# Moving one copy and one sum across a step boundary, and regrouping block products, in an attention and two-layer kernel

### Which function is being tuned?

```python
mask = q_assign[:, :, :, None] == k_assign[:, :, None, :]
scores = np.where(mask, scale * np.matmul(q, k.transpose(0, 1, 3, 2)), -1000000000.0)
attn = np.exp(scores - np.max(scores, axis=-1, keepdims=True))
attn = attn / (np.sum(attn, axis=-1, keepdims=True) + 1e-09)
x = np.matmul(attn, v)            # then laid out as 1536 x 512
...
h = x @ w_in
g = np.maximum(h, 0.0) + np.log1p(np.exp(-np.abs(h)))   # layer 1
g = h * np.clip(h + 3.0, 0.0, 6.0) / 6.0                # layer 2
x = g @ w_out
```

### Which lines change?

In attention the two parts of a mask step on VectorE hold 2 and 4 tiles, where they held 4 and 2, and the signal on TensorE moves accordingly. In the dense stage the first high part of step 2's weights and the copy x1 of step 1 stand in ScalarE's program of step 0 between the tiles 1 and 2, and the sum U2 of step 1 stands in VectorE's program of step 0; one split of w_out moves behind the first tile in step 1. On TensorE the block products of step 1 and of layer 2's steps stand in other places: in layer 2 four products, six block products, three products, six block products.

```diff
--- before.py
+++ after.py
@@ -955,14 +955,17 @@
                     y_wide(e - 1, 3)
                 if step == 1 and e == 3:
                     output(2, NT - 1)
-                if k:
+                if k > 1:
                     x1_copy(k)
-                if 0 < k < LAST_STEP - 1:
+                if 1 < k < LAST_STEP - 1:
                     a_high(k + 1, 0)
                 if k:
                     hid_high(k - 1, 3)
+                if k > 1:
                     w_out_high(2 * k)
                 tile(k, 0)
+                if k == 1:
+                    w_out_high(2)
                 if k == 0:
                     o_copy(NH - 1, 1)
                 if 0 < k < LAST_STEP - 1:
@@ -973,6 +976,9 @@
                     for i in ((0,), (1,), (2,), (3, 4), (5,), (6,))[step - 1]:
                         b_high(e + 1, i)
                 tile(k, 1)
+                if k == 0:
+                    a_high(2, 0)
+                    x1_copy(1)
                 tile(k, 2)
                 hid_high(k, 1)
                 if k:
@@ -1032,7 +1038,7 @@
 
             def sim_tops_part(n, part):
 
-                tiles = slice(0, 4) if part == 0 else slice(4, NT)
+                tiles = slice(0, 2) if part == 0 else slice(2, NT)
                 count = tiles.stop - tiles.start
                 s = s_ps[0][:, S + tiles.start * W:S + tiles.stop * W]
                 best = sim_max[:, 2 * tiles.start:2 * tiles.stop]
@@ -1181,8 +1187,9 @@
                     hid_value(k - 1, 3)
                 if step == 1 and e in (1, 2):
                     y_rest(e - 1, 1)
+                if k > 1:
+                    u2_sum(k)
                 if k:
-                    u2_sum(k)
                     hid_low(k - 1, 3)
                 if e + 1 < BLOCKS and step >= 2:
                     for i in ((0,), (1,), (2,), (3, 4), (5,), (6,))[step - 2]:
@@ -1197,6 +1204,8 @@
                     c21_sum(k)
                     hid_low(k, 0)
                 hid_value(k, 1)
+                if k == 0:
+                    u2_sum(1)
                 hid_value(k, 2)
                 if k:
                     c21_sum(k)
@@ -1240,7 +1249,7 @@
                     i = 2 * k + j
                     last = pe.matmul(sim_third(k)[:, j * W:(j + 1) * W], qk_raw[:, n % 2, i * P:(i + 1) * P],
                                      cent_f[:, n % H].rearrange("p r c -> p (r c)"), start=True, stop=True)
-                if k:
+                if k != 1:
                     last.then_inc(sims, 1)
 
             def turn_tops(n):
@@ -1415,11 +1424,11 @@
                 for i in range(N_PRODUCTS):
                     product(k, i)
                     if k - 1 < 2 * STEPS:
-                        for _ in range((0, 2, 0, 2, 0, 2, 2)[i] if k > 1 else (0, 0, 0, 2, 2, 2, 2)[i]):
+                        for _ in range((0, 2, 0, 2, 0, 2, 2)[i] if k > 1 else (0, 0, 0, 4, 0, 2, 2)[i]):
                             second_wide(k - 1, u)
                             u += 1
                     else:
-                        for _ in range((0, 3, 0, 3, 0, 3, 3)[i]):
+                        for _ in range((0, 0, 0, 6, 0, 0, 6)[i]):
                             second_out(k - 1, u)
                             u += 1
```

### What does the profiler show before the change?

How to read it: one execution, slowest core, us unless ns; L and a number is a source line. 1 busy time by engine, 2 the same in 40 slices (tenths; PEclk the granted TensorE clock), 3 DMA queues, 4 the chain that set the end, 5 groups by cost and what they waited for, 6 DMA issues and landing times.

```text
span 751.7 us, 13200 instructions
## 1 busy us (share of the span) xinstructions
PE 741.6 (99%) x4374; PEld 680.2 (90%) x4374; DVE 527.9 (70%) x790; ACT 519.9 (69%) x1061; POOL 548.6 (73%) x492
## 2 busy tenths in 40 slices
PE   9999999999999799999999999999999999999998
PEld 7899999999989799999999999999898988989886
DVE  6988888888887668685567867665777654555542
ACT  5788888888887777878797787764655546454443
POOL 6446659879849889797768989767997777765640
PEclk9999999999999899999999999999999999999999
DMA  7578677778761411222111312132121314112102
GB/s 207 132 173 192 158 174 192 159 176 197 175 169 23 130 57 57 73 84 66 62 57 56 99 57 72 57 88 68 56 71 57 99 57 146 65 57 88 39 29 85
DMA packets 43475, 76.19 MB, mean 101 GB/s; under 512 B 8560, under 2 KB 14928, under 8 KB 43408
## 3 DMA queue, kind: packets, MB, share of 16 engines
q1 hardware_dynamic: 43264, 75.05, 36.8%
q10 hardware_dynamic: 144, 0.30, 0.1%
HBM read 47.64 MB, written 4.67 MB: 70 GB/s over the span
## 4 chain that ended last, share of the span: by engine, by line
PE 97%; DVE 1%; ACT 1%; issue 0%; POOL 0%; ACTq 0%; DVEq 0%; POOLq 0%
PE s_ps L1349 10%; PE s_ps L1351 10%; PE s_ps L1350 10%; PE o_ps L1318 9%; PE pt_ps L1298 9%; PE s_ps L1284 5%; PE s_ps L1286 4%; PE pt_ps L1405 3%; PE pt_ps L1406 3%; PE pt_ps L1404 3%; PE s_ps L1241 2%; PE s_ps L1371 2%; PE s_ps L1406 2%; PE s_ps L1372 2%; PE s_ps L1405 2%; PE pt_ps L1371 2%
## 5 line engine op out<-in xcount | busy, mean ns | idle before, releaser
L646 POOL TENSOR_TENSOR a_lo<-w_in_raw,a_hi 128x512 fp32r<-128x512 f32 x96 | 124.0, 1304 | 68.4 <-ACT a_hi L909 67.9
L1349 PE MATMUL s_ps<-b_hi,a_hi 128*128 128x384 f32 x448 | 151.7, 339 | 4.2 <-ACT x L817 4.2
L1351 PE MATMUL s_ps<-b_hi,a_lo 128*128 128x384 f32 x448 | 151.4, 338 | 0.0
L1350 PE MATMUL s_ps<-b_lo,a_hi 128*128 128x384 f32 x448 | 151.1, 337 | 0.0
L1161 DVE TENSOR_TENSOR hid_lo<-hid,hid_hi 128x384 fp32r<-128x384 f32 x128 | 119.5, 953 | 1.7 <-ACT hid_hi L895 1.0
L652 POOL TENSOR_TENSOR w_out_lo<-w_out_raw,w_out_hi 128x512 fp32r<-128x512 f32 x64 | 91.0, 1421 | 39.8 <-ACT w_out_hi L918 39.7
L1065 DVE TENSOR_TENSOR p_lo<-pt_ps,p_hi 128x512 fp32r<-128x512 f32 x144 | 99.0, 687 | 22.3 <-ACT p_hi L800 19.6
L800 ACT ACTIVATE p_hi<-pt_ps 128x512 fp32r<-128x512 f32 x144 | 86.0, 597 | 30.0 <-PE pt_ps L1298 30.0
L1059 DVE TENSOR_REDUCE neg_max<-s_ps 128x1 f32<-128x768 f32 x96 | 91.1, 948 | 0.7
L1349 PEld LDWEIGHTS s_ps<-b_hi,a_hi 128*128 128x128 f32 x448 | 84.9, 190 | 7.1 <-issue 4.5
L791 ACT ACTIVATE probs<-s_ps,neg_max 128x768 f32<-128x768 f32 x96 | 86.3, 899 | 2.2 <-DVE neg_max L1059 1.4
(11 more groups left out here) (191 smaller groups left out, 1844.9 us busy)
## 6 DMA issues: line engine op xcount, KB each, us to landing
w_in_raw<-in_w_in SPq DMA_DIRECT2D x64, 256.0 KB, 3.4
w_out_raw<-in_w_out SPq DMA_DIRECT2D x64, 256.0 KB, 2.7
qk_raw<-in_qk SPq DMA_DIRECT2D x16, 384.0 KB, 3.5
v_raw<-in_v SPq DMA_DIRECT2D x16, 192.0 KB, 3.9
kb<-qk_lo SPq DMA_DIRECT2D x16, 192.0 KB, 2.9
inv_all<-inv_dram SPq DMA_DIRECT2D x16, 192.0 KB, 3.7
o_low<-o_sb SPq DMA_DIRECT2D x16, 192.0 KB, 2.9
out_y<-y_out SPq DMA_DIRECT2D x12, 256.0 KB, 2.7
```

Of the source, the lines that this page charges most:

```text
L646: pool.tensor_tensor(lo[:, 2 * part:2 * part + 2], raw[:, part % 2], hi[:, 2 * part:2 * part + 2].bitcast(f32), ALU.subtract).then_inc(a_r ...
L1349: pe.matmul(dst, a_h[:, a, d], b_h[:, b, d], start=opens and d == 0, stop=False, skip_group_check=True)
L1350: pe.matmul(dst, a_h[:, a, d], b_l[:, b, d], start=False, stop=False, skip_group_check=True)
L1351: last = pe.matmul(dst, a_l[:, a, d], b_h[:, b, d], start=False, stop=d == 1, skip_group_check=True)
```

### What were the times without the change?

| what | value |
|---|---|
| time, median of 3 (lowest to highest) | 753.22 us (752.69 to 753.83) |
| the profiled execution: its time / its span | 753.38 us / 751.7 us |
| TensorE matmul busy | 741.6 us (99%) |
| VectorE, ScalarE, GpSimd busy | 70%, 69%, 73% |
| TensorE waits over 1 us, by the waits view | 4.2 us for x1, 1.3 us for probs (3 times), 1.0 us at the start |
| granted clock, 240 to 262 us | 0.84 (1.00 in the other stretches looked at) |
| TensorE busy, 240 to 262 us | 17.82 us of 22.00 |
| one softplus tile on ScalarE (Abs, Exp, Ln), from 251.32 | 0.52, 0.52 and 0.61 us, done at 253.02 |
| matmul starts around a change of kind, layer 2 | 600.85 (384 columns), 601.02 (512), 601.25 (512) |

### Did it help?

The edit hardly moved the run time (-0.25%).

The changed kernel takes 751.43 us (median of 10 runs, 749.82 to 752.48) against 753.10 us (median of 10, 752.55 to 754.17) of the kernel before in the same session: ratio 0.9975, 95% interval 0.9967 to 0.9983. The profiled execution took 752.22 us with a span of 750.5 us; the profiled one before had a span of 751.7 us. The profiled execution is a long one: it is the only one of the ten with a granted clock of 0.993 over the whole span, and the two with 1.000 took 749.82 and 749.99 us. Lines of kernel.py behind the edits moved by 9 (L1349 is now L1358).

What follows compares the result with a forecast made beforehand. TensorE, busy in 99% of the span, was taken to set the time. Gains of 1.9 us and 0.3 us, with zero for the mask pieces, gave 751.0 us, range 749.0 to 752.7.

Steps and rivals of the forecast that it cites:

- a gain of 1.9 us that was claimed: Dense stage, step 1: the earlier copy x1 shortens TensorE's pause; counted as -1.9 us in the sum.
- Either way 1.7 to 2.1 us remain: Step 1: with the clock low or high, the earlier copy x1 keeps a gain of 1.7 to 2.1 us.
- that of the low clock: Step 1 after TensorE's 4.2 us wait: 384-column matmuls take 0.52 us instead of 0.34, counted as 2.2 us.
- the weight piece held the copy: ScalarE, step 0: copy x1 stands behind a 0.62 us weight piece whose data land at 250.63, so runs from about 251.2.
- A change of kind costs no gap: Layer 2 on TensorE: matmul pitch does not depend on the neighbour, 0.23 us one way and 0.17 the other.
- at most some tenths: Layer 2 on TensorE: longer runs of block products bring at most some tenths; -0.3 us in the sum.
- The mask pieces: I count zero: Attention: mask pieces are VectorE work where TensorE hardly waits, so their new split gains zero.
- The way to the other side: Four products in a row: VectorE late, TensorE waits 0.3 us in some fifteen steps, 4.5 us, kernel 755.5 us; slower 0.09.

### Why was the prediction right in the number and wrong in its steps?

The forecast was 751.0 us, 749.0 to 752.7, faster; 751.43 us was measured. The number held by luck: a gain of 1.9 us that was claimed did not come, and two that were counted at 0.3 us and at nothing gave about 1.5 us each when made alone.

What made the kernel faster is the order of layer 2's block products and the split of the mask pieces. The first, alone, gave ratio 0.9980 (751.95 against 753.50 us): a step of layer 2 fell from 15.71 to 15.57 us. The second, alone, gave 0.9978 (752.02 us): a head of attention fell from 14.12 to 14.02 us. The moves around step 1 of the dense stage, alone, gave 0.9999 (753.14 us).

- **"Either way 1.7 to 2.1 us remain" in step 1: wrong.** The forecast was that the earlier copy shortens TensorE's pause and that this gain stays, whether the clock falls or not. The pauses came nearly as forecast: TensorE resumed at 251.34 us (forecast 251.8) and the block products started at 255.77 (forecast 255.4), so 3.05 us of pause stood where 4.18 had. Where the clock fell, the term that failed is that of the low clock, taken as 2.2 us at most, and the same or less after the change. A step of layer 1 lasts 15.65 us undisturbed; 21.73 less that and less the pauses leaves 3.0 us of low clock (3.2 us in the profile with the moves around step 1 alone), against 1.6 to 1.8 us in four profiles with step 1 as before, and 2.5 us in the one that the forecast was read from. TensorE was at half speed from 252.46 to about 259.2 us, 5.5 us of it work, where behind the one pause of 4.18 us it worked so for 2.9 to 4.8 us. Step 3 then lasted 16.29 us, 0.5 more, with a wait of 0.2 us for a low part. Where the clock did not fall, the gain was missing too: with the moves around step 1 alone, five of 12 executions had a granted clock of 1.00 and took 752.82 us in the median, where the kernel before took 752.88 in the 21 of 33 executions that had 0.998 and 753.78 in the 12 that had 0.995, like the one that the forecast was read from. None of the five was profiled, so what took the gain there stays open. That the weight piece held the copy was seen in advance; with the moves around step 1 alone, and the piece left where it was, the clock stayed at 1.00, step 1 took 17.64 us and the kernel 750.98 us (ratio 0.9969).
- **"A change of kind costs no gap", layer 2 brings "at most some tenths": wrong.** The forecast compared two single pitches of 0.23 and 0.17 us. The difference is spread over several matmuls at a few hundredths of a microsecond: 0.025 us in the first product behind three block products or more, and 2.04 instead of 2.08 us for the second nine matmuls of a run. That is 0.13 us a step; the 13 undisturbed steps from 17 to 30 gave 1.7 us, and step 19 took 0.6 back.
- **"The mask pieces: I count zero", since TensorE hardly waits: wrong.** A head won 0.10 us, and from head 0 to head 13 it came to 1.35 us (1.1 to 1.5 us against four other profiles with attention as before). The row maximum stands behind the mask piece on VectorE, the exponential behind the maximum, and TensorE's transposes behind the exponential; they came 0.23 us behind the last output matmul once in each head, where they now come 0.18 us behind it, and that set of transposes took 0.71 us where it now takes 0.65. The other distances between the matmuls of a head stayed the same. With 0.2 us of extra work put ahead of the maximum, the head was back at 14.13 us and the kernel at 753.05 us. A wait shorter than the listed tail of the matmul before it is in no row of waits. The Trainium skill's page "Perfetto Trace Analysis", section "Tensor Engine Instruction (MATMUL, LD_WEIGHTS)", says that "the TE profile time is a model, not a measurement"; this trace agrees: a matmul of 384 columns is listed with 0.33 us where the next starts 0.17 us later.
- **The way to the other side: right in kind, small in size.** The fear was that four products in a row make TensorE wait for VectorE's first sum, U2. It did, but in one step of layer 2, not in fifteen: 0.52 us in step 19, which lasted 16.33 us. The timeline of the changed kernel there:

```profile
537.47 1.65 DVE L1161 SCALAR_TENSOR_TENSOR hid<-hid,u 128x384 f32<-128x384 f32 x1
...
538.87 0.34 PE L1360 MATMUL s_ps<-b_hi,a_lo 128*128 128x384 f32 x1
539.04 0.54 DVE L1087 TENSOR_TENSOR u<-x,s_ps 128x384 f32<-128x384 f32 x1
...
539.73 0.41 PE L1358 MATMUL s_ps<-b_hi,a_hi 128*128 128x384 f32 x1 [0.52 <-DVE u L1087]
```

VectorE comes to the sum late, behind an operation that takes 1.65 us here and 0.55 us at 719.05 us. GpSimd ran a subtraction of 1.61 us beside it (from 537.09); that the two slow each other was not tested.

What stays open: the two effective parts alone gave 1.5 us each in their medians, together and with step 1's moves 1.7 us, less than the sum. In the profile a slower step 3 takes 0.5 us of the difference, and the executions of the changed kernel differ by their clock: two with 1.000 over the whole span took 749.82 and 749.99 us, four with 0.998 took 750.80 to 751.83, and four with 0.993 or 0.995 took 751.49 to 752.48. The rest is not accounted for. Two of the three profiles with the 2 and 4 split (all but the one with the extra maximum) had an early stretch of low clock, 0.83 and 0.88 over 10 to 20 us, and head 0's first output product came at 25.58 and 25.60 us, against 23.81 to 24.70 in the six others. It does not come in every execution, as the two with 1.000 show. Whether the split makes it more frequent was not tested.

### What carries over to other kernels?

Where an engine is busy 99% of the time, compare the length of a repeated unit (a head, a step) between kernels to a hundredth of a microsecond: the two gains here, 0.10 us a head and 0.13 us a step, are in no row of waits. Work that stands ahead of a reduction on the path counts even if the engine that needs the result seems never idle. When a pause is shortened, ask what comes next: two shorter pauses, 3.05 us together, cost 6.1 us with the low clock around them here, and one pause of 4.18 us cost 5.7 to 6.7 us. And an operation that waits for a load must not stand ahead of the one that ends the pause.

### What did the runs show of the hardware?

- The cost of the clock after the same pause varies between executions. With step 1 unchanged and a pause of 4.18 us each time, step 1 lasted 21.40, 21.46, 21.64, 21.66 and 22.30 us; the granted clock over 250 to 262 us was 0.86 in the first four and 0.72 in the last. Of 33 executions of the kernel before, 12 had a granted clock of 0.995 over the whole span and a median of 753.78 us, and 21 had 0.998 and 752.88 us. The low level is 1.2 GHz: the pitch of 384 columns was 0.32 us instead of 0.17. The Trainium skill's page "TensorE: Matmul & The Clock Gate", section "What's actually happening", says of the number of slow matmuls at the start of a kernel that "it's run-variable". These five profiles show the same behind a pause, with 0.9 us between them.
- A pause of 1.67 us ahead of the block products of step 1 left the clock at 1.00. In two other profiles the clock fell 1.1 and 1.0 us after the end of a pause of 1.85 and 2.31 us, and stayed low for about 6.7 us, with a second pause of 1.20 and 0.77 us inside that stretch.
- Matmuls of 512 columns, each with its own weights, ran at 0.231 us in the first nine of a run behind matmuls of 384 columns and at 0.227 us in the next nine. The same three accumulators took 2.08 us where they came first in a run and 2.04 us where they came behind three others.
